# Mixture-of-experts tiles: gate logits in a buffer of their own, row gathers one tile further ahead, expert 1's weight split spread over two steps

### What does this kernel compute?

```python
def reference(...):
    attn_out = _attn_ref(q, k, v, mem_k, mem_v)       # chunked attention, 4 x 8 heads x 768 x 64
    x = attn_out.transpose(0, 2, 1, 3).reshape(3072, 512)
    x = _moe_ref(x, w_in, w_out, g_ln)                # h = x@w_in; h*softmax(h); layer norm; @w_out
    return _moe2_ref(x, ...)                          # below

def _moe2_ref(x, w_gate, w_output_gate, w1, w2):      # N, D, E, F = 3072, 512, 8, 1024
    logits = x @ w_gate
    e_idx = np.argmax(logits, axis=1)
    probs = softmax(logits)
    gate_w = probs[np.arange(N), e_idx]
    eom = 1.0 / (1.0 + np.exp(-(x @ w_output_gate)))
    for e in range(E):
        mask = e_idx == e
        h = np.maximum(x[mask] @ w1[e], 0.0)
        out[mask] = gate_w[mask, None] * eom[mask, e, None] * (h @ w2[e])
    return out
```

### What does the change do?

The 16 logits of each gathered tile are copied by GpSimd into `tile_logits`, of two buffers; the maximum, the exponentials and the sigmoid read that copy. The gather waits for the copy and no longer for the exponentials. In GpSimd's step the order was gather of tile t+3, scatter, transfers of rows t+3; it is gather of tile t+4, copy of the logits of t+3, scatter, transfers of rows t+3. VectorE's low split of expert 1's w2 (four pieces) stood at the end of its step 2; two pieces now stand in step 3 behind `gate_max`, and two behind that step's `turn_x`. ScalarE's high split of the same weights stays in step 2.

```diff
@@ gather (GpSimd)
-                at_least(pool, gexp_s, t.i - 1)
+                at_least(pool, tlog_s, t.i - 1)
...
+            def copy_tile_logits(t):
+                pool.wait_ge(gat_s[t.par], t.half * 16 + 16)
+                at_least(pool, gexp_s, t.i - 1)
+                pool.sem_inc(issued_s, 1)
+                nc.gpsimd.tensor_copy(tile_logits[:, t.par, :], xs[t.par][:, DM:YW]).then_inc(tlog_s, 1)
@@ GpSimd's order
             gather(At(0, 0), EARLY * P)
             gather(At(0, 1), EARLY * P)
             root(At(0, NBLK - 1))
+            copy_tile_logits(At(0, 0))
+            copy_tile_logits(At(0, 1))
...
             def step(t):
-                gather(t + 3)
+                gather(t + 4)
+                copy_tile_logits(t + 3)
                 if by_pe(t):
                     scatter(t + -1)
                 elif not by_pe(t + -1):
                     scatter(t + -2)
                 quads_x(t + 3)
...
             gather(At(0, 3))
+            copy_tile_logits(At(0, 2))
             gather(At(0, 4))
+            copy_tile_logits(At(0, 3))
             quads_x(At(0, 4))
+            gather(At(0, 5))
+            copy_tile_logits(At(0, 4))
             scatter(At(0, 0))
@@ gate_exp (ScalarE)
-                nc.scalar.activation(gexp[:, p, :], xs[p][:, DM:DM + E], ACT.Exp, bias=gmax[:, p:p + 1],
+                nc.scalar.activation(gexp[:, p, :], tile_logits[:, p, 0:E], ACT.Exp, bias=gmax[:, p:p + 1],
...
-                nc.scalar.activation(gout[:, p:p + 1], xs[p][:, bass.ds(e + (DM + E), 1)], ACT.Exp,
+                nc.scalar.activation(gout[:, p:p + 1], tile_logits[:, p, bass.ds(e + E, 1)], ACT.Exp,
@@ gate_max (VectorE)
-                dve.wait_ge(gat_s[p], t.half * 16 + 16)
+                dve.wait_ge(tlog_s, t.i + 1)
...
-                nc.vector.tensor_reduce(gmax[:, p:p + 1], xs[p][:, DM:DM + E], AX.X, ALU.max, negate=True).then_inc(gmax_s, 1)
+                nc.vector.tensor_reduce(gmax[:, p:p + 1], tile_logits[:, p, 0:E], AX.X, ALU.max, negate=True).then_inc(gmax_s, 1)
@@ step_c (VectorE)
                 xt(t + 1)
                 gate_max(t + 1)
+                if isinstance(t.i, int) and t.i == 3:
+                    pieces(1, 1, range(0, 2))
...
                 turn_x(t + 2)
-                if isinstance(t.i, int) and t.i == 2:
-                    pieces(1, 1)
+                if isinstance(t.i, int) and t.i == 3:
+                    pieces(1, 1, range(2, W1C // CH))
```

More of the change, by code:

```diff
@@ L137, in build @@
         logits = common.take("logits", [P, NBLK, E], F32)
-        row_tbl = common.take("row_tbl", [P, NTILE + 3], I32)
+        row_tbl = common.take("row_tbl", [P, NTILE + 4], I32)
         expert_tbl = common.take("expert_tbl", [P, 3, NTILE + 1], I32)
@@ L157, in build @@
         rows_out = common.take("rows_out", [P, 2], I32)
+        tile_logits = common.take("tile_logits", [P, 2, 2 * E], F32)
         odd_at = common.at
@@ L375, in build @@
         rows_out_s = sem("rows_written")
+        tlog_s = sem("tile_logits_copied")
         gmax_s = sem("tile_logits_max")
@@ L709, in ending @@
                 pool.wait_ge(x_quads_s, (t + (3 - ROWS_BY_PE)).i * QUADS * 16)
+                pool.wait_ge(gat_s[(t + 3).par], (t + 3).half * 16 + 16)
             last = last_tile(pool)
             gather(At(0, 3))
+            copy_tile_logits(At(0, 2))
             gather(At(0, 4))
+            copy_tile_logits(At(0, 3))
             quads_x(At(0, 4))
+            gather(At(0, 5))
+            copy_tile_logits(At(0, 4))
             scatter(At(0, 0))
@@ L1407, in _, with pieces @@
             gate_value(At(0, 1))
-            def pieces(part, e_next):
+            def pieces(part, e_next, chunks=range(W1C // CH)):
                 def emit(slot):
-                    for c in range(W1C // CH):
+                    for c in chunks:
                         hi = part * W1C + c * CH
```

### What did one profiled run look like?

The page is one execution under the profiler, slowest core; times in us unless marked ns, Lnnn a source line. Parts: engine busy times, 40 slices in busy tenths (PEclk is TensorE's granted clock), DMA queues, the critical chain, the costliest instruction groups (busy, mean ns, idle before and its releaser), DMA issues.

```text
span 692.9 us, 19646 instructions
## 1 busy us (share of the span) xinstructions
PE 670.4 (97%) x6624; PEld 577.4 (83%) x6625; DVE 457.5 (66%) x824; ACT 349.1 (50%) x825; POOL 229.0 (33%) x480
## 2 busy tenths in 40 slices
PE   8898989999999999999999979999999999999996
PEld 7777889899989989989988767888888888788885
DVE  4776678777777767767816548645867676677542
ACT  5755556656656656664425427224454445454220
POOL 0323134644411111121120444444453434445341
PEclk9999999999999999999999999999999999999999
DMA  9915866786675566552246598954979797974432
GB/s 347 386 40 191 279 183 193 219 237 206 168 216 147 172 197 179 152 140 77 63 126 196 171 249 221 245 137 95 277 203 278 205 286 204 237 182 110 100 97 57
DMA packets 81312, 129.35 MB, mean 187 GB/s; under 512 B 11950, under 2 KB 47662, under 8 KB 81136
## 3 DMA queue, kind: packets, MB, share of 16 engines
q1 hardware_dynamic: 56016, 87.85, 42.4%
q0 software_dynamic: 9408, 24.07, 11.5%
q10 hardware_dynamic: 15840, 16.78, 10.9%
HBM read 80.02 MB, written 14.09 MB: 136 GB/s over the span
## 4 chain that ended last, share of the span: by engine, by line
PE 85%; issue 3%; DVE 3%; DMA 3%; ACT 2%; ACTq 1%; SPq 1%; POOL 0%; DVEq 0%; POOLq 0%
PE banks L1475 77%; PE banks L1525 4%; PE banks L1494 2%; DMA v_sb<-v_win 2%; DMA x_quads<-xs 1%; DVE slots_hi_lo L1415 1%; DMA prob_quads<-prob 1%; ACT prob L755 1%; PE banks L1641 1%; ACTq L872 1%; DVE e_sb L1095 0%; PE banks L1665 0%; DVE uT_lo L1071 0%; ACT e_sb L784 0%; DVE hmax L1088 0%
## 5 line engine op out<-in xcount | busy, mean ns | idle before, releaser
L1475 PE MATMUL banks<-slots_hi_lo,rT_hi 128*128 128x512 f32 x464 | 143.3, 390 | 0.3 <-issue 0.3
L1475 PE MATMUL banks<-slots_hi_lo,xsT_hi 128*128 128x512 f32 x464 | 125.0, 391 | 5.2 <-issue 4.0
L1475 PEld LDWEIGHTS banks<-slots_hi_lo,xsT_hi 128*128 128x128 f32 x464 | 86.4, 188 | 25.3 <-issue 7.7
L1475 PEld LDWEIGHTS banks<-slots_hi_lo,rT_hi 128*128 128x128 f32 x464 | 86.8, 188 | 18.9 <-issue 1.1
L1475 PE MATMUL banks<-slots_hi_lo,rT_lo 128*128 128x512 f32 x232 | 90.3, 389 | 0.0
L1475 PE MATMUL banks<-wout_hi,uT_hi 128*128 128x264 f32 x384 | 81.3, 293 | 2.0 <-ACT x L818 1.7
L1475 PE MATMUL banks<-wout_lo,uT_hi 128*128 128x264 f32 x384 | 78.4, 285 | 0.0
L1475 PE MATMUL banks<-wout_hi,uT_lo 128*128 128x264 f32 x384 | 78.1, 285 | 0.0
L668 POOL DMA_DIRECT2D x_quads<-xs x108 | 61.1, 571 | 38.4 <-DMA xs<-x_rows,rows_now 32.5
L1475 PE MATMUL banks<-slots_hi_lo,xsT_lo 128*128 128x512 f32 x232 | 71.4, 389 | 0.0
L1275 DVE TENSOR_TENSOR rT_lo<-banks,rT_hi 128x1024 fp32r<-128x1024 f32 x29 | 35.5, 1224 | 51.7 <-ACT rT_hi L883 49.5
(11 more groups left out here) (180 smaller groups left out, 1195.6 us busy)
## 6 DMA issues: line engine op xcount, KB each, us to landing
raw_w<-experts SPq DMA_DIRECT2D x112, 256.0 KB, 4.2
r_quads<-r_sb ACTq DMA_DIRECT2D x104, 128.0 KB, 4.4
v_sb<-v_win SPq DMA_DIRECT2D x24, 512.0 KB, 5.8
k_sb<-k_win SPq DMA_DIRECT2D x22, 512.0 KB, 4.0
u_quads<-u_sb SPq DMA_DIRECT2D x88, 128.0 KB, 3.3
x_quads<-xs POOLq DMA_DIRECT2D x108, 64.0 KB
x_rows<-x SPq DMA_DIRECT2D x24, 264.0 KB, 2.1
q_sb<-q_t SPq DMA_DIRECT2D x24, 256.0 KB, 3.3
```

What stands on the lines that cost most here:

```text
L1475: ins = mm(o, lhs, rhs(part, k, n), start=(k == first and lhs is not None and part == 0 and parts == (0, 1)), stop=(k == final and parts = ...
```

### What were the times without the change?

| what | value |
|---|---|
| time, median of 3 runs | 692.99 us (692.84 to 693.49) |
| the profiled execution | 694.7 us, span 692.9 us, granted clock 0.998 |
| PE (matmul) busy | 670.4 us, 97% of the span |
| DVE busy | 457.5 us, 66% |
| ACT busy | 349.1 us, 50% |
| POOL busy | 229.0 us, 33% |
| chain that ended last | PE 85%, issue 3%, DVE 3%, DMA 3%, ACT 2% |

### Did it help?

The edit cost 3.0% of the run time.

The changed kernel takes 714.41 us (710.31 to 715.95, four runs) where the kernel before takes 693.24 us: a ratio of 1.0298, 95% interval 1.0271 to 1.0324, 21 us slower. Its profiled execution ran 714.28 us with a span of 712.6 us, against 694.7 and 692.9.

A forecast was written before the change was run, and what follows sets the result against it. TensorE was taken to bound the stage, so only its few gaps could be won. Terms -1.9 + 0.3 + 0.3 - 0.4 = -1.7 us took 692.99 to 691.3 us, range 688.8 to 693.6.

The forecast's parts named there:

- the 3.00 us before tile 4 go: TensorE's largest gap, before tile 4's hidden product: moving VectorE's pieces away removes its 3.00 us, not simply off the end.
- gathers one tile further ahead land sooner: Later steps: gathers landing sooner should close TensorE's 0.39 us gap, entered as -0.4 us in the sum.
- two of four weight loads start later: Next expert's w2: about 1 MB less competes, so tile 5's rows land near 408.5 instead of 410.44, gaining about 1.9 us.
- the two pieces behind the transpose of tile 5 cost 0.3 us: VectorE at tile 5: 2.3 us of pieces delay its low part, but about 0.3 us stays after one more hidden product.
- The way to the other side: Tile 5: extra gather and its landing wait push transfers back 3 us, rows land near 412.5; 695 us with the pieces.

### Why was the prediction wrong?

I forecast 691.3 us, 1.7 us faster; the kernel took 714.41 us.

The main cause: with gathers one tile further ahead and still two row buffers, each gather has to wait until the row transfers that GpSimd issued just before it have landed, and GpSimd executes its queue in order, so the next row transfers wait behind that gather and the scatter. GpSimd waits 94.4 us for such landings between 420 and 690 us, and row transfers go out every 11.57 us (6.20 us of landing and 5.37 us of GpSimd's work) instead of every 10.72, TensorE's own pace: over 24 tiles that makes 20.4 us. With a third row buffer and the rest of the change kept, the kernel took 692.09 us, ratio 1.0008 (0.9985 to 1.0031); with the gathers alone put back to their old distance, 693.0 us. With a wait for the row transfers issued just before added to the kernel before, and nothing else, it took 734.16 us in one run.

- The step that the 3.00 us before tile 4 go: right. TensorE is busy for all of 395 to 405 us, and also when the split alone is moved.
- The step that gathers one tile further ahead land sooner and so close a gap of 0.39 us in the later steps: this step failed, by sign and size. I took the sooner place in the program for a sooner start. I costed the extra gather once, as 2 us of work ahead of tile 5's transfers, and didn't follow what its wait for a buffer turns into when it repeats on every tile. The window that lost 0.39 us lost 3.03, and over the whole kernel TensorE's pauses grew by 12.6 us.
- The step that two of four weight loads start later, so that tile 5's rows land near 408.5 us, with their transfers issued 1 to 1.5 us later than before: half right. The whole change landed them by 409.18, in an execution that reached the stage 2.06 us sooner (first gather at 344.33, before at 346.39), so 411.24 on the clock of before, where it was 410.44. With the gathers at their old distance and the split moved they were transposed at 405.84, the first gather at 343.53: 408.70 on that clock. So without the extra gather the rows landed about where I had forecast; that the lighter traffic did it wasn't isolated. The extra gather and copy ahead of the transfers cost more: these were issued at 403.04, on the clock of before at 405.10, which is 3.19 us later than 401.91.
- The step that the two pieces behind the transpose of tile 5 cost 0.3 us in the end, which with the earlier rows would have made the split a gain of over 1 us: too small a cost by the trace. With the split alone moved, the two pieces stand for 2.32 us between the transpose (405.96) and tile 5's low part, inside a pause of TensorE of 3.80 us; before, there were pauses of 3.00 and 0.81 us. The time came out at a ratio of 1.0013 (0.9984 to 1.0043), no gain clear of noise.
- The way to the other side that I named (tile 5's transfers pushed back by 3 us, 695 us in all) came close to the 3.19 us, but saw the gather in front of the transfers only at one tile.
- The prediction left out the clock. After the pause of 6.19 us before tile 5 the granted clock fell to the lower of its levels:

```profile
408.00:411.00 3.00, 0.00 (x0) 0.00 (x0) 1.82 (x3) 0.60 (x1) 0.86 (x2) 0.83 0.01 4
411.00:414.00 3.00, 0.78 (x2) 0.68 (x3) 2.97 (x5) 0.49 (x3) 2.99 (x6) 0.50 0.93 212
414.00:417.00 3.00, 3.00 (x9) 2.33 (x8) 1.88 (x3) 2.94 (x4) 0.37 (x1) 0.53 0.99 267
417.00:420.00 3.00, 3.00 (x14) 2.46 (x14) 0.39 (x4) 1.87 (x2) 0.00 (x0) 1.00 0.81 225
```

These windows of the changed kernel (length, busy of TensorE first, clock third from the end) show 0.50 and 0.53, that is 1.2 of 2.4 GHz, once TensorE works again, and 9 products in 3 us where the next 3 us hold 14. Over the kernel TensorE is busy for 7.1 us more on the same products; the other 12.6 us of the 19.7 are pauses. The 7.1 us aren't a cause of their own beside the loop, though: from 403 to 611 us the chain that ended last runs through row transfers and GpSimd and holds no product, so slower products there fill time in which TensorE would have paused. What the lower clock adds to the time wasn't isolated.

One thing in the loop stays argued and not isolated. Twelve of the 24 steps split an expert's weights. From the landing to the next issue GpSimd takes 5.6 to 6.4 us in eleven of them (in the twelfth it waited 3.46 us more for something that the profile doesn't name) and about 4.6 us in the steps without a split, because the landing releases VectorE's transpose and split and GpSimd's gather at the same time (last section). That is some 1.5 us each, by estimate 18 us of the 20.4: with 4.6 us everywhere the loop would be 6.2 + 4.6 = 10.8 us, hardly over TensorE's pace. So the wait makes the loop, and that collision may give it most of its excess. How much of the loss would be left without it was not tried. Nor was the slow loop of another order taken apart: with the scatter put ahead of the gather the kernel still took 709.68 us, and there GpSimd waited at the scatter for the results that VectorE scales (103.6 us) and hardly for landings (6.8 us).

### What carries over to other kernels?

A prefetch is as deep as its buffers, not as its place in the program: before moving a load one step ahead, write down which transfer frees its buffer and where that transfer is issued. If it is the one issued just before on the same in-order queue, the queue becomes a loop of landing time plus all work behind the wait, and it should be compared with the pace of the bounding engine (here 11.6 against 10.7 us). Either add the buffer with the distance, or leave the distance (here the buffer took the loss away and won nothing beyond that); and a pause taken away at one tile is won only if the next tile's input is early too.

### What did the runs show that I had not expected?

GpSimd slows down beside VectorE's weight split. A copy of 128 row numbers that takes 0.19 us took 1.17 us, about one piece of that split (1.2 us), and the gather's issue 1.46 to 2.02 us instead of 1.09 (in the changed kernel, for example, the gather issued at 490.05 us took 1.89 us and the copy at 492.11 took 1.17, while VectorE made four pieces):

```profile
489.78 4.60 DVE L1432 TENSOR_TENSOR slots_hi_lo<-raw_w,slots_hi_lo 128x1024 fp32r<-128x1024 f32 x4
```

The mean of the copy ahead of the scatter was 0.68 us over 24 steps, 0.18 us with a third buffer, where it no longer runs beside the split. The Trainium skill, page "SBUF — State Buffer", section "Who interferes with whom", says that a VectorE instruction with two inputs in SBUF contends with a GpSimd instruction that reads SBUF, and that the shared port pair is an exclusive lock. This trace agrees: the pieces have two such inputs, and the 1.17 us of the copy are about one piece.

The pause that the split was to remove had its like one tile on: three kernels that left tile 4 without a pause (the split moved alone, the gathers at their old distance, the third buffer) paused 2.75 to 3.80 us before tile 5, at a total time equal to that of before within the noise.
